# In the first batch, q and k are transposed into the MLP's two PSUM banks instead of those of the product with V

## Chip, cores and metric

The kernel runs on one core of a Trainium2 chip. The metric is the device time of one execution in microseconds (us). TensorE (PE) multiplies and transposes into PSUM, VectorE (DVE) and ScalarE (ACT) read PSUM and SBUF, GpSimd (POOL) works on SBUF, and SyncE (SP) issues the DMAs. The engines run their own lists of instructions and meet at semaphores.

## What is computed

Four batches of eight attention heads of 576 rows and 64 columns, with a causal mask and a decay that comes from the running sum of log f. Its output, 2304 rows of 512, goes through an MLP of 2048 hidden units, and that through a soft mixture of eight experts.

```python
scores = scale * q @ k.T + cum[:, None] - cum[None, :]   # causal
attn = softmax(scores)
x = (attn @ v) laid out as (2304, 512)
h = x @ w_in
x = (h * sigmoid(1.702 * h)) @ w_out
return soft_mixture_of_experts(x, phi, w1, w2)
```

## The kernel before

**Stages.** The attention of batch 0 runs alone (the first call in `run`, L375). Then the attention of batch b+1 is interleaved with the MLP of batch b, in "units" of twelve products (L1032). The MLP of the last batch and the experts close the kernel. `batch_steps` (L87 to L165) writes the order of the steps out by hand, one list for each engine; the branch `if begin` (L139 to L152) is the first batch, and covers nine slots (0 to 8). Slot 8 already scores the first head of batch 1.

**A head** passes through these steps. `qk`: six transposes on PE (L917) turn q into the upper and k into the lower 64 partitions of a PSUM area of 576 columns. ACT rounds both (L572, L574), and DVE computes what the rounding lost (L700 for q, L704 for k). `dup`: ACT and DVE copy both parts of k to the other 64 partitions (L591, L709). `score`: PE multiplies q and k into `yb` (L938, L940) in four groups, DVE adds the decay and takes the row minimum (L721), ACT takes the exponent (L580). `norm`: DVE and ACT scale by the row sums (L735 to L740, L587). `pt`: PE transposes the probabilities into `zb` (L957) in four groups, ACT and DVE split them (L597, L746). `pv_first` and `pv`: PE multiplies them with V (L981), eight products and then six, ACT and DVE add the halves of the result (L602, L752). `vsplit` splits V (L728 on DVE, L527 on POOL).

**Order in a slot of the first batch.** In slot s, PE does pt(0), pt(1) of head s-1; score groups 1, 2 of head s; qk of head s+1; pt(2); score group 3; pt(3); pv_first of head s-1; score group 0 of head s+1 (called "early"); pv of head s-1. DVE does pt(0), score 1, pt(1), score 2, qk, pt(2), score 3, dup, pt(3), V's split, norm, early, pv. Four of the slots also have a cast of MLP weights on DVE (L694).

**PSUM.** There are four pairs of banks: `mb` for the MLP, `xb` for both q and k (columns from 224) and the product with V (columns from 256), `yb` for scores, `zb` for transposed probabilities. So in `xb` the two uses exclude each other: qk waits until the product of the head before the last was read (`o_sum`, L913), and pv_first of head n waits until q and k of head n+2 were read by ACT and DVE (`k_lo`, `k_hi`, L970 to L972). `mb` stands idle through the first batch.

Of the kernel before, what the change touches and what calls it, by code (L numbers as in the profile page):

```python
# [22 lines left out]
F32 = mybir.dt.float32  # L23
F32R = mybir.dt.float32r
ALU = mybir.AluOpType
ACT = mybir.ActivationFunctionType
AX_X = mybir.AxisListType.X

P = 128
BATCH, HEADS, SEQ, DIM = 4, 8, 576, 64  # L30
# [6 lines left out]
LD = 96  # L37
# [7 lines left out]
QK_AT = 224  # L45
# [18 lines left out]
INV_SQRT_D = DIM ** -0.5  # L64
# [5 lines left out]
def wait_from(eng, sem, count):  # L70

    if not isinstance(count, int) or count > 0:
        eng.wait_ge(sem, count)
# [13 lines left out]
def batch_steps(engine, begin, heads, following, mlp):  # L87

    if not heads:
        return [(0, ("unit", u)) for u in range(UNITS)]
    units = place_units()
    steps = []  # L100
    for slot in range(0 if begin else 1, HEADS + 1):
        ahead, s = divmod(slot, HEADS)
        scoring = following or slot < HEADS
        more = following or slot + 1 < HEADS
        before = slot > 0
        gaps = iter(units[(slot - 1) * GAPS:slot * GAPS] if mlp and slot else ())

        def f(n=1):
            return [(0, u) for _ in range(n) for u in next(gaps, [])]

        def at(yes, *step):
            return [(ahead, step)] if yes else []

        def following_head(*kinds):
            n_ahead, n = divmod(slot + 1, HEADS)
            return [(n_ahead, (kind, n) if kind != "score" else (kind, n, 0)) for kind in kinds] if more else []

        def score(i):
            return at(scoring, "score", s, i)

        def pt(i):
            return at(before, "pt", s - 1, i)

        qk = following_head("qk")
        dup = following_head("dup")
        early = following_head("score")
        norm = at(scoring, "norm", s)
        end = at(scoring, "vsplit", s) + norm
        pv_first, pv = at(before, "pv_first", s - 1), at(before, "pv", s - 1)

        xs = [at(s == 0 and before, "xsplit", t) for t in range(KM)]

        early_x = xs[0] + xs[1] + xs[2]

        if begin and slot == 0:
            steps += [(0, st) for st in (("load", 0), ("qk", 0), ("dup", 0), ("score", 0, 0))
                      if st[0] != "score" or engine != "act"]
        steps += following_head("load")
        if begin:  # L139

            steps += [(0, ("weights", t)) for t in {1: (0, 1), 4: (2,), 5: (3,), 6: (4,), 7: (5,)}.get(slot, ())]
            steps += [(0, ("split", slot - 3))] if 2 < slot < 7 else []

            if engine == "pe":
                steps += pt(0) + pt(1) + score(1) + score(2) + qk + pt(2) + score(3) + pt(3) + pv_first + early + pv
            elif engine == "act":
                steps += (pt(0) + score(0) + pt(1) + score(1) + qk + pt(2) + score(2) + dup + pt(3) + score(3)
                          + norm + early_x + pv + xs[3])
            else:
                steps += (pt(0) + score(1) + pt(1) + score(2) + qk + pt(2) + score(3) + dup + pt(3)  # L150
                          + end + early + early_x + pv + xs[3])
            continue  # L152
        late = at(s != 1, "pv", s - 2)
        if engine == "pe":
            steps += (pt(0) + f() + pt(1) + f() + score(1) + score(2) + f() + pt(2) + qk + f() + score(3)
                      + f() + pt(3) + f() + early + f() + pv_first + pv + f(2))
        elif engine == "act":
            steps += (pt(0) + score(0) + f() + pt(1) + f() + score(1) + f() + pt(2) + qk + f() + score(2)
                      + dup + pt(3) + f() + score(3) + f() + norm
                      + (early_x + f() + pv + xs[3] if s == 0 else pv + f()) + f(2))  # L160
        else:
            steps += (f() + pt(0) + f() + score(1) + pt(1) + late + f() + score(2) + pt(2)
                      + qk + f() + score(3) + pt(3) + dup + f() + end + early + f()
                      + (early_x + f() + pv + xs[3] if s == 0 else f()) + f(2))
    return steps  # L165


def build(nc, q, k, v, f, w_in, w_out, phi, w1, w2, out):
    ctx = ExitStack()
    with ctx:  # L170
# [56 lines left out]
        qs = sb("qs", [P, 2, SEQ], F32R, att_mem)  # L227
        kh = sb("kh", [P, 2, SEQ], F32R, att_mem)
        kl = sb("kl", [P, 2, SEQ], F32R, att_mem)
# [54 lines left out]
        mb = pb("mb")  # L284
# [4 lines left out]
        xbf = xb[:, :, :].rearrange("p a n -> p (a n)")  # L289
        ybf = yb[:, :, :].rearrange("p a n -> p (a n)")  # L290
        qk_ps = xbf[:, QK_AT:QK_AT + SEQ]
        pv_ps = xbf[:, PV_AT:PV_AT + SEQ]


# [19 lines left out]
        k_hi = sem("k_hi")  # L314
# [18 lines left out]
        o_sum = sem("o_sum")  # L333
# [230 lines left out]
        def _(act):  # L564
# [1 line left out]
            nc.scalar.activation(logf, f_sb, ACT.Ln).then_inc(f_log, 1)  # L566

            def step(b, m, st):
                if st[0] == "qk":
                    par = st[1] % 2  # L570
                    act.wait_ge(qk_tr, b * 8 + st[1] + 1)
                    nc.scalar.activation(qs[0:64, par, :], qk_ps[0:64, :], ACT.Copy,  # L572
                                         scale=-INV_SQRT_D).then_inc(q_hi, 1)
                    nc.scalar.copy(kh[0:64, par, :], qk_ps[64:P, :]).then_inc(k_hi, 1)  # L574
                elif st[0] == "score":
                    s, par = st[1], st[1] % 2
                    for i in SCORE_ORDER[st[2]]:
# [5 lines left out]
                elif st[0] == "norm":  # L583
                    par = st[1] % 2
# [3 lines left out]
                elif st[0] == "dup":  # L588
                    n, par = b * 8 + st[1], st[1] % 2
# [79 lines left out]
        def _(dve):  # L669
# [24 lines left out]
                nc.vector.tensor_copy(hi[:, t, :], stage[:, t % 2, :]).then_inc(w_hi, 1)  # L694

            def step(b, m, st):
                if st[0] == "qk":
                    n, par = b * 8 + st[1], st[1] % 2
                    dve.wait_ge(q_hi, n + 1)
                    nc.vector.scalar_tensor_tensor(  # L700
                        out=qs[64:P, par, :], in0=qk_ps[0:64, :], scalar=-INV_SQRT_D,
                        in1=qs[0:64, par, :].bitcast(F32), op0=ALU.mult, op1=ALU.subtract).then_inc(q_lo, 1)
                    dve.wait_ge(k_hi, 2 * n + 1)
                    nc.vector.tensor_tensor(kl[0:64, par, :], qk_ps[64:P, :], kh[0:64, par, :].bitcast(F32),  # L704
                                            ALU.subtract).then_inc(k_lo, 1)
                elif st[0] == "dup":
                    par = st[1] % 2
# [194 lines left out]
        def _(pe):  # L902
# [3 lines left out]
            pe.wait_ge(phi_in, 16)  # L906

            def step(b, m, st):
                if st[0] == "qk":
                    s = st[1]  # L910
                    n = b * 8 + s
                    pe.wait_ge(qk_dma[s % 2], b * 128 + 32 * (s // 2 + 1))
                    wait_from(pe, o_sum, n - 2)  # L913
                    wait_from(pe, k_lo, n)
                    wait_from(pe, k_hi, 2 * n - 1)
                    for i in range(NLD):
                        ins = tr(qk_ps[:, LD * i:LD * i + LD],  # L917
                                 qk_in[:, s % 2, i, :, :].rearrange("p x d -> p (x d)"), ident[0:LD, 0:LD])
                    ins.then_inc(qk_tr, 1)
                elif st[0] == "score":  # L920
# [40 lines left out]
                elif st[0] in ("pv_first", "pv"):  # L961
                    s = st[1]
                    par = s % 2
                    n = b * 8 + s
                    first = st[0] == "pv_first"
                    if first:
                        pe.wait_ge(p_lo, 4 * n + 2)
                        pe.wait_ge(v_split, n + 1)
                        wait_from(pe, o_sum, n)
                        if not isinstance(n, int) or n + 2 < BATCH * HEADS:  # L970
                            pe.wait_ge(k_lo, n + 3)
                            pe.wait_ge(k_hi, 2 * n + 5)  # L972
                    else:
                        pe.wait_ge(p_lo, 4 * n + 4)
                    for q0, q1 in ((0, 256), (256, SEQ)):
                        tiles = [kt for kt in ((0, 1) if first else (2, 3, 4)) if P * kt < q1]
                        for kt in tiles:
                            lo = max(q0, P * kt)
                            at = KOFF[kt] + lo - P * kt
                            for x in (pth, ptl):  # L980
                                ins = mm(pv_ps[:, lo:q1], vs[:, par, kt, :], x[:, at:at + q1 - lo],  # L981
                                         start=(kt == 0 and x is pth), stop=(kt == (1 if q1 == 256 else 4) and x is ptl),
                                         skip_group_check=True)
                    if not first:
                        ins.then_inc(attended, 1)
                elif st[0] == "unit":
                    unit(b, m, st[1])
# [160 lines left out]
```

## Time and profile before

| | us |
|---|---|
| median of 3 runs | 829.54 |
| lowest, highest | 828.99, 830.79 |
| span of the profiled execution | 840.3 |
| that execution's own time | 842.1 |

The profiled execution spends 1.8 us outside its span, and is 12.6 us longer than the median. Busy shares over its span are 90% for PE, 65% for DVE, 47% for ACT and 36% for POOL. The granted clock in the rows (PEclk) is a share of 2.4 GHz: 1.00 is the upper level, and 0.50 the lower one of 1.2 GHz.

### The profile page before, as it was taken

How to read it: one execution, taken by the hardware profiler on the slowest of the kernel's cores; microseconds unless marked ns; L12 is line 12 of the kernel's file. 1: busy time of each engine (PE TensorE's matmuls, PEld its weight loads, DVE VectorE, ACT ScalarE, POOL GpSimd, SP SyncE). 2: the span in 40 equal slices, each digit the busy share in tenths (PEclk: the TensorE clock that was granted, in tenths of full speed). 3: DMA queues.
4: the chain of work that ended last, by engine and by line, in shares of the span. 5: the costliest groups of instructions: out<-in, count | busy, mean ns of one | idle time of the engine just before them, and what ended most of it. 6: DMA issues, size and time to landing. Idle time of an engine off the chain costs nothing.

```text
span 840.3 us, 16662 instructions
## 1 busy us (share of the span) xinstructions
PE 758.1 (90%) x5865; PEld 699.4 (83%) x5865; DVE 544.3 (65%) x1462; ACT 395.8 (47%) x935; POOL 303.2 (36%) x298
## 2 busy tenths in 40 slices
PE   3778779999999889999999899999998999996996
PEld 2667678999999789999998889998998999993552
DVE  5898967777777567777777577777774443424323
ACT  4776855555464454646464464645543222111113
POOL 0022025454554044535353063635460776620000
PEclk9987979999999689999999699999998999995995
DMA  3434312323333113333333013333320545496986
GB/s 94 97 83 96 83 38 80 93 77 92 91 96 103 45 42 89 91 92 87 86 86 103 20 51 87 93 92 85 89 74 14 175 139 181 139 354 241 376 328 226
DMA packets 96518, 96.77 MB, mean 115 GB/s; under 512 B 61296, under 2 KB 61296, under 8 KB 96432
## 3 DMA queue, kind: packets, MB, share of 16 engines
q1 hardware_dynamic: 96432, 95.66, 38.0%
q8 instruction: 50, 0.82, 0.4%
q14 instruction: 36, 0.29, 0.1%
HBM read 90.84 MB, written 4.79 MB: 114 GB/s over the span
## 4 chain that ended last, share of the span: by engine, by line
PE 62%; DVE 12%; DMA 8%; issue 7%; ACT 6%; POOL 4%; SPq 1%; ACTq 0%; DVEq 0%; POOLq 0%
PE mb L1032 36%; PE xb L981 6%; PE yb L938 5%; DMA qk_in<-in_k 5%; PE zb L957 3%; PE mb L1007 2%; DMA ring_b<-in_moe_w 2%; PE xb L917 2%; ACT prob L580 2%; DMA stage<-in_moe_w_in 2%; POOL wil L556 1%; DVE prob L740 1%; POOL wol L556 1%; PE mb L1005 1%; PE mb L1071 1%
## 5 line engine op out<-in xcount | busy, mean ns | idle before, releaser
L1032 PE MATMUL mb<-xh,wih 128*128 128x288 f32 x512 | 161.4, 315 | 8.0 <-DVE xl L757 4.3
L1032 PE MATMUL mb<-gh,woh 128*128 128x288 f32 x512 | 157.6, 308 | 1.3 <-DVE x2t L813 0.8
L1032 PE MATMUL mb<-xl,wih 128*128 128x288 f32 x512 | 152.9, 299 | 0.0
L1032 PE MATMUL mb<-xh,wil 128*128 128x288 f32 x512 | 152.8, 298 | 0.0
L1032 PE MATMUL mb<-gh,wol 128*128 128x288 f32 x512 | 150.8, 294 | 0.0
L1032 PE MATMUL mb<-gl,woh 128*128 128x288 f32 x512 | 150.8, 294 | 0.0
L539 POOL TENSOR_TENSOR gl<-hid,gh 128x288 fp32r<-128x288 f32 x128 | 112.2, 883 | 81.0 <-ACT gh L625 80.7
L556 POOL TENSOR_TENSOR wol<-stage,woh 128x512 fp32r<-128x512 f32 x64 | 82.6, 1291 | 127.5 <-DVE woh L694 127.5
L580 ACT ACTIVATE prob<-prob,m_row 64x576 f32<-64x576 f32 (+4 forms) x160 | 96.5, 604 | 54.2 <-DVE m_row L721 53.7
L806 DVE SCALAR_TENSOR_TENSOR hid<-gate,mb 128x288 f32<-128x288 f32 x128 | 57.9, 453 | 96.6 <-ACT gate L631 95.4
L556 POOL TENSOR_TENSOR wil<-stage,wih 128x512 fp32r<-128x512 f32 x64 | 82.6, 1290 | 90.3 <-DVE wih L694 90.3
L1032 PEld LDWEIGHTS mb<-xh,wih 128*128 128x128 f32 x512 | 98.7, 193 | 9.2 <-issue 4.5
L631 ACT ACTIVATE gate<-mb 128x288 f32<-128x288 f32 x128 | 52.7, 412 | 108.1 <-PE mb L1032 107.6
L1032 PEld LDWEIGHTS mb<-xl,wih 128*128 128x128 f32 x512 | 98.8, 193 | 0.0
L1032 PEld LDWEIGHTS mb<-gh,woh 128*128 128x128 f32 x512 | 96.2, 188 | 2.8 <-DVE x2t L813 1.1
L1032 PEld LDWEIGHTS mb<-xh,wil 128*128 128x128 f32 x512 | 98.2, 192 | 0.0
L1032 PEld LDWEIGHTS mb<-gl,woh 128*128 128x128 f32 x512 | 96.3, 188 | 0.0
L597 ACT CAST pth<-zb 128x512 fp32r<-128x512 f32 (+1 forms) x128 | 63.1, 493 | 70.0 <-PE zb L957 69.2
L1032 PEld LDWEIGHTS mb<-gh,wol 128*128 128x128 f32 x512 | 96.1, 188 | 0.0
L746 DVE TENSOR_TENSOR ptl<-zb,pth 128x512 fp32r<-128x512 f32 (+1 forms) x128 | 73.0, 570 | 21.6 <-ACT pth L597 20.1
L721 DVE CUSTOM_DVE_ANT_0 prob<-yb,cum_b 64x576 f32<-64x576 f32 (+4 forms) x160 | 83.5, 537 | 4.5 <-issue 4.3
L957 PE MATMUL zb<-ident,prob 128*128 128x128 f32 x480 | 77.3, 287 | 4.8 <-DVE prob L740 2.5
(142 smaller groups left out, 1425.0 us busy)
## 6 DMA issues: line engine op xcount, KB each, us to landing
stage<-in_moe_w_in SPq DMA_DIRECT2D x64, 256.0 KB, 3.3
stage<-in_moe_w_out SPq DMA_DIRECT2D x64, 256.0 KB, 2.7
ring_a<-in_moe_w SPq DMA_DIRECT2D x16, 1024.0 KB, 7.9
ring_b<-in_moe_w SPq DMA_DIRECT2D x14, 1024.0 KB, 12.0
cum_b<-cum_dram SPq DMA_DIRECT2D x32, 288.0 KB, 3.9
qk_in<-in_q SPq DMA_DIRECT2D x32, 144.0 KB, 3.1
qk_in<-in_k SPq DMA_DIRECT2D x32, 144.0 KB, 4.1
v_in<-in_v SPq DMA_DIRECT2D x32, 128.0 KB, 3.4
```

The costliest lines, as they stand in the source:

```text
L539: pool.tensor_tensor(gl[:, i % FT, HALF * (i // FT):HALF * (i // FT + 1)], hid[:, i % RING, :], gh[:, i % FT, HALF * (i // FT):HALF * (i / ...
L556: pool.tensor_tensor(lo[:, t, :], stage[:, t % 2, :], hi[:, t, :].bitcast(F32), ALU.subtract).then_inc(w_lo, 1)
L580: nc.scalar.activation(prob[0:r, par, POFF[i]:POFF[i] + w], prob[0:r, par, POFF[i]:POFF[i] + w], ACT.Exp, bias=m_row[0:r, par, i:i + 1], s ...
L597: nc.scalar.copy(pth[:, lo:hi], zb[:, c % 2, 0:hi - lo]).then_inc(p_hi, 1)
L631: nc.scalar.activation(gate[:, j % RING, :], mb[:, u % 2, 0:HALF], ACT.Tanh, scale=GATE / 2).then_inc(h_tanh, 1)
L721: nc.vector.tensor_tensor_reduce(prob[0:r, par, o:o + w], ybf[0:r, base:base + w], cum_b[0:r, par, 0:w], 1.0, 3e38, ALU.add, ALU.min, m_ro ...
L746: nc.vector.tensor_tensor(ptl[:, lo:hi], zb[:, c % 2, 0:hi - lo], pth[:, lo:hi].bitcast(F32), ALU.subtract).then_inc(p_lo, 1)
L806: nc.vector.scalar_tensor_tensor(out=hid[:, j % RING, :], in0=gate[:, j % RING, :], scalar=1.0, in1=bank[:, 0:HALF], op0=ALU.add, op1=ALU. ...
L938: mm(ybf[0:r, base + k0:base + k0 + kw], qs[:, par, P * i:P * i + r], x[:, par, k0:k0 + kw], start=not last, stop=last, skip_group_check=True)
L957: ins = tr(zb[:, c % 2, at:at + P], prob[:, par, POFF[i] + P * kt:POFF[i] + P * kt + P], swapped if back else ident)
L981: ins = mm(pv_ps[:, lo:q1], vs[:, par, kt, :], x[:, at:at + q1 - lo], start=(kt == 0 and x is pth), stop=(kt == (1 if q1 == 256 else 4) an ...
L1032: ins = mm(bank[:, 0:HALF], a[:, t, P * (j % 4):P * (j % 4) + P], x[:, t, cols], start=(i == 0), stop=(i == 11))
```

## The change

In the first batch (`begin`), the transposes of q and k go to the same columns of `mb`, under the name `qk_apart`, and ACT and DVE read them there. That qk no longer waits for `o_sum`. `pv_first` of the first batch no longer waits for `k_lo` and `k_hi`. No instruction is added or removed but waits, the order of each engine's list is unchanged, and the later batches keep both waits.

```diff
-        qk = following_head("qk")
+        qk = following_head("qk_apart" if begin else "qk")
-        pv_first, pv = at(before, "pv_first", s - 1), at(before, "pv", s - 1)
+        pv_first, pv = at(before, "pv_first", s - 1, begin), at(before, "pv", s - 1)
         if begin and slot == 0:
-            steps += [(0, st) for st in (("load", 0), ("qk", 0), ("dup", 0), ("score", 0, 0))
+            steps += [(0, st) for st in (("load", 0), ("qk_apart", 0), ("dup", 0), ("score", 0, 0))
...
+        qk_apart = mb[:, :, :].rearrange("p a n -> p (a n)")[:, QK_AT:QK_AT + SEQ]
...
-                if st[0] == "qk":
+                if st[0] in ("qk", "qk_apart"):
                     s = st[1]
                     n = b * 8 + s
+                    dst = qk_ps if st[0] == "qk" else qk_apart
                     pe.wait_ge(qk_dma[s % 2], b * 128 + 32 * (s // 2 + 1))
-                    wait_from(pe, o_sum, n - 2)
+                    if st[0] == "qk":
+                        wait_from(pe, o_sum, n - 2)
...
                         wait_from(pe, o_sum, n)
-                        if not isinstance(n, int) or n + 2 < BATCH * HEADS:
+                        if not st[2] and (not isinstance(n, int) or n + 2 < BATCH * HEADS):
                             pe.wait_ge(k_lo, n + 3)
                             pe.wait_ge(k_hi, 2 * n + 5)
```

## Rows read from the trace of the kernel before

**Rows 1.** The page's section 4: the chain that ended last, by engine.

```profile
PE 62%; DVE 12%; DMA 8%; issue 7%; ACT 6%; POOL 4%; SPq 1%; ACTq 0%; DVEq 0%; POOLq 0%
```

**Rows 2.** Stretches: length, busy us of PE, PEld, DVE, ACT, POOL, then PEclk, DMA share, GB/s.

```profile
0.00:113.00 113.00, 78.08 (x454) 68.54 (x454) 95.60 (x283) 78.54 (x175) 14.31 (x23) 0.88 0.37 88
```

**Rows 3.** Waits from 15 to 115 us: total, times, longest.

```profile
PE xb L981 <- DVE kl L704: 13.9, 8, 1.8
```

**Rows 4.** Timeline of PE: start, us, operation, count, idle before and releaser.

```profile
60.00 0.28 PE L957 MATMUL zb<-ident,prob 128*128 128x128 f32 x1
62.09 0.55 PE L981 MATMUL xb<-pth,vs 128*128 128x256 f32 x1 [1.80 <-DVE kl L704]
...
64.14 0.44 PE L938 MATMUL yb<-kh,qs 128*64 128x288 f32 x1
...
83.40 0.29 PE L957 MATMUL zb<-ident,prob 128*128 128x128 f32 x1
85.23 0.36 PE L981 MATMUL xb<-pth,vs 128*128 128x256 f32 x1 [1.54 <-DVE kl L704]
...
86.20 0.31 PE L981 MATMUL xb<-ptl,vs 128*128 128x320 f32 x1
86.78 0.32 PE L938 MATMUL yb<-kh,qs 128*64 128x288 f32 x1 [0.27 <-DVE kl L709]
...
88.25 0.28 PE L981 MATMUL xb<-ptl,vs 128*128 128x64 f32 x1
89.31 1.20 PE L957 MATMUL zb<-ident,prob 128*128 128x128 f32 x9 [0.79 <-DVE prob L740]
```

**Rows 5.** Timeline of DVE: the copy of k's low part, in six of nine slots.

```profile
31.86 0.45 DVE L709 CAST kl<-kl 64x576 fp32r<-64x576 f32 x1
...
41.78 0.45 DVE L709 CAST kl<-kl 64x576 fp32r<-64x576 f32 x1
...
62.94 0.45 DVE L709 CAST kl<-kl 64x576 fp32r<-64x576 f32 x1
...
74.28 0.46 DVE L709 CAST kl<-kl 64x576 fp32r<-64x576 f32 x1
...
86.08 0.46 DVE L709 CAST kl<-kl 64x576 fp32r<-64x576 f32 x1
...
106.33 0.45 DVE L709 CAST kl<-kl 64x576 fp32r<-64x576 f32 x1
```

**Rows 6.** Line L752 from 20 to 115 us: DVE's idle time before it, times.

```profile
  ACT olow L602: 2.1, 5
```

**Rows 7.** Timeline of DVE: the longest and the shortest of these five idle times.

```profile
67.78 0.75 DVE L752 TENSOR_TENSOR xst<-xb,olow 64x576 f32<-64x576 f32 x1 [0.98 <-ACT olow L602]
...
78.38 0.75 DVE L752 TENSOR_TENSOR xst<-xb,olow 64x576 f32<-64x576 f32 x1 [0.25 <-ACT olow L602]
```

**Rows 8.** Stretches of PE alone: length, busy us, PEclk, DMA share, GB/s.

```profile
37.80:41.20 3.40, 1.61 (x16) 1.00 0.04 8
41.20:44.60 3.40, 3.40 (x15) 0.50 0.36 85
...
61.70:68.50 6.80, 6.41 (x27) 0.50 0.42 88
68.50:75.30 6.80, 4.77 (x38) 1.00 0.26 62
75.30:82.10 6.80, 6.80 (x30) 0.50 0.59 145
```

**Rows 9.** Timeline of DVE in the slot whose transposes ran at the lower clock.

```profile
80.70 0.69 DVE L721 CUSTOM_DVE_ANT_0 prob<-yb,cum_b 128x512 f32<-128x512 f32 x1 [0.64 <-issue]
...
83.43 0.75 DVE L700 SCALAR_TENSOR_TENSOR qs<-xb,qs 64x576 fp32r<-64x576 f32 x1 [0.46 <-ACT qs L572]
```

**Rows 10.** Timeline: the weight cast on DVE, and PE's first product of the MLP.

```profile
57.25 0.41 DVE L694 CAST wih<-stage 128x512 fp32r<-128x512 f32 x1
57.58 0.68 DVE L746 TENSOR_TENSOR ptl<-zb,pth 128x512 fp32r<-128x512 f32 x1
...
114.61 0.60 PE L1032 MATMUL mb<-xh,wih 128*128 128x288 f32 x1 [4.31 <-DVE xl L757]
```

**Rows 11.** A stretch at the end of batch 1's interleaved part, all engines.

```profile
283.40:300.40 17.00, 13.82 (x65) 12.86 (x65) 6.05 (x16) 5.23 (x10) 0.00 (x0) 0.50 0.01 3
```

More of the change, by code:

```diff
@@ L568, in step @@
             def step(b, m, st):
-                if st[0] == "qk":
+                if st[0] in ("qk", "qk_apart"):
                     par = st[1] % 2
+                    src = qk_ps if st[0] == "qk" else qk_apart
                     act.wait_ge(qk_tr, b * 8 + st[1] + 1)
-                    nc.scalar.activation(qs[0:64, par, :], qk_ps[0:64, :], ACT.Copy,
+                    nc.scalar.activation(qs[0:64, par, :], src[0:64, :], ACT.Copy,
                                          scale=-INV_SQRT_D).then_inc(q_hi, 1)
-                    nc.scalar.copy(kh[0:64, par, :], qk_ps[64:P, :]).then_inc(k_hi, 1)
+                    nc.scalar.copy(kh[0:64, par, :], src[64:P, :]).then_inc(k_hi, 1)
                 elif st[0] == "score":
@@ L696, in step @@
             def step(b, m, st):
-                if st[0] == "qk":
+                if st[0] in ("qk", "qk_apart"):
                     n, par = b * 8 + st[1], st[1] % 2
+                    src = qk_ps if st[0] == "qk" else qk_apart
                     dve.wait_ge(q_hi, n + 1)
                     nc.vector.scalar_tensor_tensor(
-                        out=qs[64:P, par, :], in0=qk_ps[0:64, :], scalar=-INV_SQRT_D,
+                        out=qs[64:P, par, :], in0=src[0:64, :], scalar=-INV_SQRT_D,
                         in1=qs[0:64, par, :].bitcast(F32), op0=ALU.mult, op1=ALU.subtract).then_inc(q_lo, 1)
                     dve.wait_ge(k_hi, 2 * n + 1)
-                    nc.vector.tensor_tensor(kl[0:64, par, :], qk_ps[64:P, :], kh[0:64, par, :].bitcast(F32),
+                    nc.vector.tensor_tensor(kl[0:64, par, :], src[64:P, :], kh[0:64, par, :].bitcast(F32),
                                             ALU.subtract).then_inc(k_lo, 1)
@@ L908, in step @@
             def step(b, m, st):
-                if st[0] == "qk":
+                if st[0] in ("qk", "qk_apart"):
                     s = st[1]
                     n = b * 8 + s
+                    dst = qk_ps if st[0] == "qk" else qk_apart
                     pe.wait_ge(qk_dma[s % 2], b * 128 + 32 * (s // 2 + 1))
-                    wait_from(pe, o_sum, n - 2)
+                    if st[0] == "qk":
+                        wait_from(pe, o_sum, n - 2)
                     wait_from(pe, k_lo, n)
@@ L916, in step @@
                     for i in range(NLD):
-                        ins = tr(qk_ps[:, LD * i:LD * i + LD],
+                        ins = tr(dst[:, LD * i:LD * i + LD],
                                  qk_in[:, s % 2, i, :, :].rearrange("p x d -> p (x d)"), ident[0:LD, 0:LD])
```

## The prediction

> **What bounds the kernel now.** I read the chain of the whole span first: PE carries 62% of it [rows 1], so over the kernel a saved PE stall is worth something. But the change touches only the first batch, and that stage has other limits: of its 113 us PE is busy 78.1 and DVE 95.6 [rows 2]. Next come the waits of the stage. PE stood still 13.9 us in eight places before the first product with V, until DVE had read k (L704) [rows 3]. This is the very wait that the change takes away, 1.8 us a slot at the most. The question is how much of these 13.9 us sets the pace.
>
> DVE's copy L709, once a slot, gives the period. From 31.86 to 106.33 seven periods took 74.47 us, 10.64 us each. The shortest is 41.78 - 31.86 = 9.92 us [rows 5]. In it DVE hardly paused, so I take 9.92 as the floor that DVE's own list sets. Four of the seven periods hold a weight cast too, which moves the next operation by 57.58 - 57.25 = 0.33 us [rows 10], 1.3 us in all. So the seven floors are 7 x 9.92 + 1.3 = 70.8 us, and 74.47 - 70.8 = 3.7 us are what PE (or a chain through PE) costs DVE in this stage. That is the ceiling for the direct gain, against 13.9 us of removed PE waiting: the rest of the wait lies beside DVE's work.
>
> Where do the 3.7 us sit? DVE waited before it could add up the product with V (L752) 2.1 us in five slots [rows 6], 0.98 at the worst and 0.25 at the least [rows 7]. The remaining 1.6 us are mostly in one period, 74.28 to 86.08, which took 11.80 us [rows 5], 1.5 us over 9.92 + 0.33: there DVE waited 0.64 us for score group 1 and 0.46 us for the transposed q [rows 9]. The same stretch, 75.3 to 82.1, shows the granted clock at 0.50, PE busy throughout [rows 8].
>
> **The change, part by part.**
>
> *Transposes into the other banks.* Same six transposes and the same reads by ACT and DVE, in other columns of another tensor. I cost this at nothing; nothing else touches `mb` before the first MLP unit at 114.61 [rows 10], and by then early's own waits stand for all reads of q and k.
>
> *The wait of qk for `o_sum`.* The sum it waits for is DVE's L752, as at 67.78 [rows 7], which ends before the next slot's pt and score work on PE; PE shows no idle time before L917 there. Removing it: 0.
>
> *The wait of pv_first for `k_lo` and `k_hi`.* pv_first can follow pt(3) at once. In the slot at 60.00 it would start at about 60.3 instead of 62.09 [rows 4], 1.8 us earlier. What is late next is "early", which needs DVE's dup: dup starts at 86.08 and early at 86.78, 0.70 later [rows 4, 5]. So early starts at dup + 0.70: in the slot with dup at 62.94 that is 63.64 instead of 64.14, 0.5 us earlier, and in the slot at 86.08 nothing changes, as early waits for dup there already [rows 4]. pv, ACT's L602 and DVE's L752 follow early. At an unchanged clock the gain is thus 0.5 of the 0.98 us, nothing of the 0.25 (the slot at 74.28, early waits for dup there too), and a part of the other three stalls, which share 2.1 - 0.98 - 0.25 = 0.9 us; in slots like that of 62.94 all, in slots like that of 86.08 nothing. I take two thirds, 0.6. Sum: 0.5 + 0.6 = 1.1 us, with ends of 0.5 (the three not at all) and 2.1 (all five).
>
> *Slot 8.* After it PE waits 4.31 us for DVE's xl (L757) [rows 10]; that chain hangs on DVE's own order, and pv_first's start doesn't move it: 0. Everything after begins earlier or later by what the stage gains or loses, as PE is busy there; I take that shift as passed on whole. SP's and POOL's queues are not passed by any moved step; the loads follow transposes (`qk_tr`) whose time shifts with the rest.
>
> *PE's clock.* This is the part with an unknown price. Now PE idles 1.54 to 1.8 us, and then has pv_first, early and pv to do nearly in one piece. Afterwards a slot at the full clock looks like this, from the rows of 83.40 to 89.31 [rows 4]: pt(3) ends at 83.69, pv_first takes 86.51 - 85.23 = 1.28 us and ends at 84.97, then PE idles until 86.78 (1.8 us; where the dup comes later, up to 2.1), works until 88.53 (1.75 us) and idles again 0.78 us until the normalized probabilities are there at 89.31. So the stall is not gone. It moves behind pv_first, and comes to lie directly before early, pv, and the pt(0), pt(1) and score group 1 that follow.
>
> The clock followed such stalls: it is 1.00 until 41.2 with PE busy 1.61 of 3.40 us and 0.50 just after, back at 44.6 after PE was busy throughout. In the slot at 62.09 it was 0.50 from 61.7 to 68.5, and from 75.3 to 82.1 again [rows 8]. What matters is which work the low stretch meets. The one from 41.2 met pv_first, early and pv, beside DVE's normalization, and cost DVE little. The one from 75.3 met pt, score 1 and 2 and cost 1.5 us (above). After the change pv_first is already done when the low stretch comes; early and pv at half clock take about 3 us (from 64.14 to pv's end near 67.1 [rows 4, 7]), or else PE idles between pv and pt(0), and the low stretch reaches further into pt and score 1. I price a slot with transposes and score 1 at the low clock at 1.5 us over the floor, one in which it meets early and pv alone at 0.5. With four slots of the first kind and three of the second the stage pays 4 x 1.5 + 3 x 0.5 = 7.5 us, instead of the 3.7 of now: 3.8 us more. Bounds: all seven of the second kind, 3.5 us, no change; all seven of the first kind, 10.5 us, 6.8 more.
>
> The Trainium skill speaks against the change as well: "TensorE: Matmul & The Clock Gate", section "A second HAM failure mode: psum-queue depth-cycling", says that short pauses between groups of matmuls can make the clock swing between its two levels, and that the throughput then suffers from the re-throttling. The stretches above show this swing in this kernel. The page gives no price, so the sum stands as it is.
>
> **How it stands to the median.** The profiled execution is 12.6 us over the median. A part of that is a low stretch elsewhere, such as 283.4 to 300.4 with the clock at 0.50 [rows 11]; the first batch can't hold it, having only 3.7 us over its floors. I apply differences to the median, 829.54.
>
> **The rivals.**
>
> 1. *The clock turns on the transposes (slower; my forecast).* 829.54 + 3.8 = 833.4 us, between 831.2 and 837. For it: the stall remains, 1.8 to 2.1 us in one piece plus 0.78, in every slot, and [rows 9] shows the price. Against it: in the slot at 85.23 the stall of 1.54 us was followed by no fall. It decides from about three more slots of the dear kind: each costs 1.0 us more than one of the other, the direct gain is 1.1, and 1.1 + 1.66 us must be lost to be slower by over 0.2%.
>
> 2. *The clock falls where it falls now, the gain is the direct one (same).* 829.54 - 1.1 = 828.4 us, with ends from 2.1 gained to some 1.6 lost. For it: [rows 6, 7]; DVE's list is unchanged and is the floor.
>
> 3. *The low stretches miss the critical work (faster).* With PE's pv_first always early, both 2.1 us of L752's stalls and the 1.5 us of the slot at 74.28 go: 829.54 - 3.6 = 825.9 at best, and 827 as its middle. For it: pv_first in the shadow at full clock leaves DVE a whole slack; against it: some low stretch must come and hit nothing.
>
> 4. *The change does nothing at all*: the wait for `o_sum` in pv_first or the split of V comes in its place. V's split (L728) is long done and `o_sum` too, so PE isn't held; this would give 829.5 and goes into rival 2.
>
> **How the numbers follow.** Chances: clock rival 0.42, unchanged clock 0.34, no low stretches 0.24. Within 0.2% (1.66 us, about what a measurement of this kernel can tell from no change) is the second case: faster 0.24, same 0.34, slower 0.42. The predicted time is that of the first, 833.4 us. As cases of both signs hold much, the range reaches from 826.8 (leaving out the lower half of the third case) to 836.5 (leaving out the tail of the first); the forecast's own range is 831.2 to 837.
>
> **What would show it.** PE's wait for L704 before L981 gone (13.9 us to 0), and a new one before L938 for L709 of about 2 us a slot: steps right. DVE's stall before L752 near 0: direct gain right. The period of L709 tells all: mean under 10.4 us means rival 3, near 10.5 rival 2, over 10.9 rival 1, with DVE's waits before score 1 (L721) in several slots and PEclk 0.50 over the L957 of nine transposes. I am wrong if the clock stays up or if its falls keep to pv. If the stage moves one way and the total another, the time outside the first batch, with low stretches of its own, decides.

## The result, and the profile after

| | before | after |
|---|---|---|
| median, us | 833.90 | 839.53 |
| runs, lowest to highest | 18, 828.93 to 839.19 | 18, 835.52 to 846.05 |
| ratio to before, 95% interval | | 1.0071 (1.0047 to 1.0094) |
| profiled execution, span | 842.1, 840.3 | 839.31, 837.5 |

The change makes the kernel 0.7% slower, some 5.6 to 5.9 us. The kernel before has a new median. The 829.54 us ahead of the prediction was that of three runs. They are among the 18 of the table, where they lie in the lower third, and the median of all 18 is 833.90.

The two profiled executions seem to contradict this, as the span of after is shorter. But most of a span's spread lies behind the first batch, where long low stretches of the clock such as [rows 11] come and go. PE's first product of the MLP starts at 114.61 us before [rows 10] and at 119.67 after. So the profiled execution of after was 5.1 us late there, and 7.9 us shorter from there to its end, where the two kernels have the same instructions. The first batch alone shows the change. The copy L709 of before is L712 of after, and begins in its nine slots at (timeline of DVE of the kernel after; start, duration, operation):

```profile
20.58 0.46 DVE L712 CAST kl<-kl 64x576 fp32r<-64x576 f32 x1
...
31.57 0.46 DVE L712 CAST kl<-kl 64x576 fp32r<-64x576 f32 x1
...
43.78 0.45 DVE L712 CAST kl<-kl 64x576 fp32r<-64x576 f32 x1
...
55.04 0.46 DVE L712 CAST kl<-kl 64x576 fp32r<-64x576 f32 x1
...
67.26 0.45 DVE L712 CAST kl<-kl 64x576 fp32r<-64x576 f32 x1
...
77.66 0.45 DVE L712 CAST kl<-kl 64x576 fp32r<-64x576 f32 x1
...
89.25 0.45 DVE L712 CAST kl<-kl 64x576 fp32r<-64x576 f32 x1
...
101.46 0.45 DVE L712 CAST kl<-kl 64x576 fp32r<-64x576 f32 x1
...
111.40 0.45 DVE L712 CAST kl<-kl 64x576 fp32r<-64x576 f32 x1
```

From the second to the last that is 111.40 - 31.57 = 79.8 us, against 106.33 - 31.86 = 74.5 us [rows 5]: 5.4 us more in seven periods, a mean of 11.40 us instead of 10.64. This is as large as the whole loss, within its interval. Three of the periods are of 12.2 us.

Who waited for whom from 15 to 120 us (total, times, longest; kernel after). The first line is where [rows 3] went, the last where [rows 6] went:

```profile
PE yb L943 <- DVE kl L712: 19.4, 9, 2.9
...
DVE prob L724 <- issue: 6.9, 11, 1.4
...
DVE qs L703 <- ACT qs L574: 4.1, 6, 0.9
...
DVE xst L755 <- ACT olow L604: 0.5, 1, 0.5
```

PE no longer waits ahead of the product with V (L986). It waits ahead of the next score product (L943) instead, once a slot. DVE's stall for the product with V shrank from 2.1 to 0.5 us. Its stalls for the scores (L724) grew from 3.8 to 6.9 us, and those for the transposed q (L703) from 1.7 to 4.1 us; before, these were L721 and L700:

```profile
DVE prob L721 <- issue: 3.8, 5, 1.4
...
DVE qs L700 <- ACT qs L572: 1.7, 3, 0.9
```

One slot shows the order of things (kernel after, PE's timeline, and DVE's below it):

```profile
32.29 0.32 PE L943 MATMUL yb<-kh,qs 128*64 128x288 f32 x1 [2.13 <-DVE kl L712]
34.81 2.18 PE L962 MATMUL zb<-ident,prob 128*128 128x128 f32 x9 [0.51 <-DVE prob L743]
```

```profile
36.58 0.69 DVE L749 TENSOR_TENSOR ptl<-zb,pth 128x512 fp32r<-128x512 f32 x1 [0.47 <-ACT pth L599]
37.99 0.69 DVE L724 CUSTOM_DVE_ANT_0 prob<-yb,cum_b 128x512 f32<-128x512 f32 x1 [0.72 <-issue]
39.49 0.55 DVE L724 CUSTOM_DVE_ANT_0 prob<-yb,cum_b 128x384 f32<-128x384 f32 x1 [0.20 <-issue]
41.13 0.75 DVE L703 SCALAR_TENSOR_TENSOR qs<-mb,qs 64x576 fp32r<-64x576 f32 x1 [0.88 <-ACT qs L574]
```

After 2.13 us of rest PE does early and pv, rests 0.51 us, and then needs 2.18 us for nine transposes that take 1.20 us at the full clock [rows 4]. DVE then waits 0.47 + 0.72 + 0.20 + 0.88 = 2.3 us. The granted clock of these stretches (length, busy us of PE, PEclk, DMA share, GB/s; kernel after):

```profile
31.60:33.60 2.00, 1.31 (x9) 0.99 0.25 99
33.60:40.40 6.80, 6.29 (x30) 0.50 0.35 83
40.40:47.20 6.80, 4.00 (x31) 1.00 0.17 48
47.20:50.60 3.40, 3.40 (x15) 0.50 0.54 121
50.60:57.40 6.80, 4.74 (x39) 1.00 0.15 36
57.40:64.20 6.80, 6.00 (x28) 0.50 0.53 114
```

The low stretches, 1.2 GHz, begin at 33.6, 47.2 and 57.4: 1.3 us after PE's stall ended (32.29), and in the next two slots close to the nine transposes, so that these meet it nearly whole. Before, they began at 41.2 and 61.7, and met pv_first first [rows 8].

### The profile page after: what moved, and what is told of

It is laid out like the page before. It is cut to its first block, busy times and chain, and to the rows that moved or that the text cites. A ratio compares the mean times of both kernels' runs of the same rounds, so it can differ in the third digit from the quotient of the medians.

```text
span 837.5 us, 16647 instructions
## 1 busy us (share of the span) xinstructions
PE 750.7 (90%) x5865; PEld 696.5 (83%) x5865; DVE 544.5 (65%) x1462; ACT 396.3 (47%) x935; POOL 303.9 (36%) x298
## 4 chain that ended last, share of the span: by engine, by line
PE 63%; DVE 10%; ACT 7%; issue 7%; DMA 7%; POOL 3%; SPq 2%; ACTq 0%; DVEq 0%; POOLq 0%
PE mb L1037 39%; PE yb L943 5%; PE zb L962 4%; PE xb L986 4%; DMA qk_in<-in_k 4%; DVE prob L743 2%; ACT prob L582 2%; PE mb L1012 2%; DMA ring_b<-in_moe_w 2%; PE xb L922 2%; POOL wol L557 1%; SPq L423 1%; PE yb L945 1%; PE mb L1010 1%; ACT pth L599 1%
## 5 line engine op out<-in xcount | busy, mean ns | idle before, releaser
L943 PE MATMUL yb<-kh,qs 128*64 128x288 f32 (+2 forms) x192 | 69.1, 364 | 28.5 <-DVE kl L712 26.7
L724 DVE CUSTOM_DVE_ANT_0 prob<-yb,cum_b 64x576 f32<-64x576 f32 (+4 forms) x160 | 83.5, 537 | 8.0 <-issue 7.8
## 6 DMA issues: line engine op xcount, KB each, us to landing
ring_b<-in_moe_w SPq DMA_DIRECT2D x14, 1024.0 KB, 12.2
```

The lines of the kernel that those rows point to most:

```text
L724: nc.vector.tensor_tensor_reduce(prob[0:r, par, o:o + w], ybf[0:r, base:base + w], cum_b[0:r, par, 0:w], 1.0, 3e38, ALU.add, ALU.min, m_ro ...
L943: mm(ybf[0:r, base + k0:base + k0 + kw], qs[:, par, P * i:P * i + r], x[:, par, k0:k0 + kw], start=not last, stop=last, skip_group_check=True)
```

## Experiments

Twelve runs, each against the kernel before on the same chip. x10 has the kernel of x5 and x11 that of the change. The theory: the change moves PE's stall to behind pv_first, and what is lost is the low clock that follows it and now meets transposes and scores. Rivals: the new banks or the earlier qk cost the time; DVE, ACT or the order of work cost it; only the length of one stall counts, or all idle time of PE.

The table has the mean of the last seven periods of DVE's kl copy and PEclk from 32 to 102 us, both in the one profiled execution. The next column is the granted clock of the whole span, averaged over the executions that went into the ratio, with that of the kernel before beside it in brackets. The last is the time.

| kernel | mean period | PEclk 32 to 102 | mean clock (before) | ratio to before (95%) |
| --- | --- | --- | --- | --- |
| before | 10.64 | 0.83 |  |  |
| the change | 11.40 | 0.78 | 0.938 | 1.0071 (1.0047 to 1.0094) |
| x1 banks only, wait kept | 10.70 | 0.85 | 0.942 (0.945) | 0.9981 (0.9950 to 1.0012) |
| x2 wait only, o_sum kept | 11.57 | 0.80 | 0.937 (0.945) | 1.0062 (1.0032 to 1.0092) |
| x3 change, both stretches filled | 10.14 | 1.00 | 0.959 (0.945) | 1.0012 (0.9976 to 1.0048) |
| x4 wait kept, stall filled | 10.14 | 1.00 | 0.960 (0.945) | 0.9984 (0.9951 to 1.0016) |
| x5 pv_first waits for q_lo | 10.32 | 0.98 | 0.954 (0.944) | 0.9960 (0.9927 to 0.9993) |
| x6 change, 14 dummies | 10.14 | 1.00 | 0.955 (0.944) | 0.9963 (0.9929 to 0.9998) |
| x7 as x4, borders filled | 10.14 | 1.00 | 0.961 (0.944) | 1.0015 (0.9977 to 1.0053) |
| x8 before, borders filled | 10.67 | 0.83 | 0.950 (0.944) | 1.0038 (1.0005 to 1.0071) |
| x9 second half waits for q_lo | 11.48 | 0.80 | 0.941 (0.946) | 1.0071 (1.0033 to 1.0110) |
| x10 = x5 again | 10.14 | 1.00 | 0.953 (0.946) | 1.0008 (0.9978 to 1.0038) |
| x11 = the change again | 11.34 | 0.82 | 0.937 (0.946) | 1.0080 (1.0048 to 1.0112) |
| x12 change, 7 dummies | 11.04 | 0.85 | 0.953 (0.946) | 0.9978 (0.9935 to 1.0020) |

**x1: the banks alone.**

```diff
-                        if not st[2] and (not isinstance(n, int) or n + 2 < BATCH * HEADS):
+                        if not isinstance(n, int) or n + 2 < BATCH * HEADS:
```

> q and k in the MLP's banks, without the wait of qk for o_sum, but pv_first of the first batch waits for k_lo and k_hi as before. Clock theory (the loss comes from where PE's stall lies, and from what the low clock meets after it): as the kernel before within 0.2%, mean period of DVE's kl copy about 10.6 us, PE's wait of 1.5 to 1.8 us back before L986. Rival theory (the banks themselves cost: reading q and k in mb while xb is written, or qk started earlier): slower by 0.5 to 0.7% as the full change.

No slower than the kernel before (at most 0.1%, by the interval), with its period. The banks and the dropped `o_sum` don't carry the loss.

**x2: the dropped waits of pv_first alone** (the banks must be apart for it).

```diff
-                    if st[0] == "qk":
-                        wait_from(pe, o_sum, n - 2)
+                    wait_from(pe, o_sum, n - 2)
```

> The full change but for one part: qk still waits for o_sum. Clock theory: o_sum was never waited for in the rows, so this is as slow as the full change, 0.5 to 0.9% over the kernel before, mean period 11.2 to 11.5 us. Rival theory (the earlier qk matters): as the kernel before within 0.2%.

As slow as the full change, with a mean period of 11.57 us, slightly above the 11.2 to 11.5 expected. x1 and x2 together put the loss on the waits of pv_first.

**x3 and x4: dummy products where PE stood still.** x3 is the full change with 14 behind pv_first and 6 behind pv; x4 keeps pv_first's wait (as x1) and puts 12 ahead of pv_first, behind waits for `p_lo` and `o_sum`, and 6 behind pv. The results are never read. The diff shown is x3's, without the line that places the two steps in PE's list:

```diff
+                elif st[0] == "fill":
+                    for _ in range((14, 6)[st[1]]):
+                        mm((xb, mb)[st[1]][:, 0, 0:256], ident_r[:, :], pth[:, 0:256], start=True, stop=True,
+                           skip_group_check=True)
```

> The full change, with dummy products (128x256, results never read) in PE's two idle stretches of each slot of the first batch: 14 behind pv_first into free columns of xb, 6 behind pv into mb. They add work and no wait. Clock theory: the granted clock stays near 1.00 through the stage, the mean period falls from 11.4 to 9.9 to 10.2 us, and the time to 3 to 4.5 us (0.4 to 0.5%) under the kernel before. Rival theory (DVE, ACT or the order cost the time, not the clock): added PE work changes nothing or makes it slower still, 0.7% or more over the kernel before.

> Banks apart, pv_first waits for k_lo and k_hi as before, and PE's stall ahead of it is filled with 12 dummy products into xb's free columns, 6 more behind pv. Clock theory: the clock stays up, DVE's stalls before L755 and score 1 go, mean period 9.9 to 10.3 us against 10.6, time 0.2 to 0.45% under the kernel before. Rival theory: no better than the kernel before.

The stage did what the clock theory said: from 32 to 102 us (all engines: busy us of PE, PEld, DVE, ACT, POOL, then PEclk, DMA share, GB/s) the two kernels show

```profile
32.00:102.00 70.00, 65.22 (x501) 59.22 (x500) 67.18 (x207) 56.29 (x131) 11.20 (x11) 1.00 0.35 90
```

```profile
32.00:102.00 70.00, 64.98 (x485) 57.30 (x484) 67.21 (x204) 56.30 (x131) 11.21 (x11) 1.00 0.37 90
```

while in the same stretch the full change has

```profile
32.00:102.00 70.00, 53.88 (x312) 48.86 (x312) 59.42 (x179) 49.74 (x116) 10.33 (x10) 0.78 0.32 79
```

PE does 11 us more work, and DVE gets through 207 instructions instead of 179: more work on PE made the stage shorter, 71.0 us for the seven periods instead of 79.8. So neither DVE's nor ACT's own work nor the order cost the time. A second reading of the pair: with the clock up, seven periods take 71.01 us without pv_first's wait (x3) and 70.99 us with it (x4). At the full clock the removed wait is worth nothing.

The total fell less than expected: x3 came to 1.0012, where 0.995 to 0.996 was forecast, and x4 to 0.9984, at the upper end of its 0.9955 to 0.998. The stage saves 3.5 us, 0.42%, against the kernel before. x3's interval ends at 0.9976 and leaves that out; x4's holds it, but holds 1 as well. See the end of this part.

**x6: the long stall filled alone.** As x3, without the 6 dummies behind pv.

> The full change with the 14 dummy products behind pv_first alone, so that the 0.8 us idle stretch behind pv stays. Clock theory with the long stall as the cause: clock up, mean period 10.1 us, as with both stretches filled. If the short stretch matters as well, low stretches of 3.4 us remain in some slots and the mean period is 10.5 or more.

Clock 1.00, period 10.14. The 0.8 us rest behind pv does no harm by itself.

**x5 and x10: the stall cut in two, with no work added.**

```diff
+                        if st[2]:
+                            pe.wait_ge(q_lo, n + 3)
                         if not st[2] and (not isinstance(n, int) or n + 2 < BATCH * HEADS):
```

> The full change, but pv_first of the first batch waits for q_lo (DVE's L703), 0.8 us before k_lo. So PE's stall is cut in two: some 1.0 us before pv_first and some 1.1 us before early. Clock theory: periods between those of the kernel before (10.6 us) and of the full change (11.4): about 11.0, time 0.2 to 0.6% over the kernel before; what matters is when the low clock comes. If only the single stall's length counts, with both pieces under 1.3 us the clock stays up, the mean period is 10.1 and the time 0.3 to 0.5% under the kernel before.

The expectation left two outcomes open, and in the profiled execution the second came: the clock stays up. In x5 it does so from 38.9 us on; in x10, the same kernel, it never falls between 15 and 105 us:

> The kernel in which pv_first of the first batch waits for q_lo, once more. Clock theory: again no low stretch after the first two slots, mean period 10.2 us, time 0.2 to 0.6% under the kernel before, and 0.8 to 1.2% under the full change in this call. Rival (the first such run was luck of the clock): 0.5% over the kernel before.

```profile
48.52 0.35 PE L943 MATMUL yb<-kh,qs 128*128 128x256 f32 x1 [0.23 <-DVE ptl L749]
50.09 0.36 PE L988 MATMUL xb<-pth,vs 128*128 128x256 f32 x1 [0.91 <-DVE qs L703]
52.55 0.32 PE L943 MATMUL yb<-kh,qs 128*64 128x288 f32 x1 [1.18 <-DVE kl L712]
55.07 1.20 PE L962 MATMUL zb<-ident,prob 128*128 128x128 f32 x9 [0.78 <-DVE prob L743]
```

```profile
32.00:102.00 70.00, 50.39 (x364) 43.49 (x364) 67.25 (x203) 56.32 (x132) 11.19 (x11) 1.00 0.37 90
```

These are PE's timeline of x10 in one slot (start, duration, operation, idle time before it and its releaser), and under it the stretch from 32 to 102 us of the same kernel. PE rests 0.23 + 0.91 + 1.18 + 0.78 = 3.1 us in this slot, and is busy only 50.39 of 70 us, less than in any other kernel here, yet the clock is at 2.4 GHz throughout. The nine transposes take 1.20 us again.

Two limits. First, each of the two profiles caught the execution with the highest clock of its twelve. x10's has 0.960, and the mean is 0.953. x3 and x4, whose stage had no low stretch, average 0.959 and 0.960, and the kernel before 0.945. So on the mean the half wait wins back about half of the clock that filling wins. That suggests low stretches in the stage in other executions of this kernel, which no profile here shows. Second, the first slots of x5 show such a fall, behind rests of 0.64 and 1.18 us:

```profile
30.62 0.36 PE L988 MATMUL xb<-pth,vs 128*128 128x256 f32 x1 [0.64 <-DVE qs L703]
33.08 0.32 PE L943 MATMUL yb<-kh,qs 128*64 128x288 f32 x1 [1.18 <-DVE kl L712]
35.60 2.18 PE L962 MATMUL zb<-ident,prob 128*128 128x128 f32 x9 [0.79 <-DVE prob L743]
```

Against the change the half wait is clearly faster: the median of x10 is 831.45 us, that of x11 839.28. Against the kernel before it isn't settled. x10's ratio of 1.0008 misses the forecast of 0.2% faster or more, while x5's interval lies wholly under 1.

**x9: the same waits, cut unevenly.**

```diff
                     for q0, q1 in ((0, 256), (256, SEQ)):
+                        if first and st[2] and q0:
+                            pe.wait_ge(q_lo, n + 3)
```

> The full change, but the second four of pv_first's eight products wait for q_lo (DVE's L703). The same waits' total as with all eight held there, but in pieces of about 0.4 and 1.7 us instead of 0.9 and 1.2. If the length of the longest stall in one piece decides whether the clock falls, it falls as in the kernel before (1.8 us): mean period 10.5 to 11.2 us, time 0 to 0.5% over the kernel before. If PE's total idle time in the slot decides, it does as the even split: mean period 10.1, 0.4% under.

```profile
52.45 0.42 PE L988 MATMUL xb<-pth,vs 128*128 128x320 f32 x1 [0.40 <-DVE qs L703]
...
55.00 0.47 PE L943 MATMUL yb<-kh,qs 128*64 128x288 f32 x1 [1.70 <-DVE kl L712]
```

This is PE's timeline of x9. The stalls are 0.40 and 1.70 us, 2.10 in all, as against 0.91 + 1.18 = 2.09 in x10. Only two slots show both pieces; in the others the products wait for nothing ahead of the 1.70 us, so that PE rests less there than in x10. This kernel is as slow as the change all the same, with a period of 11.48 and low stretches in most slots; the product at 55.00 already runs at half clock (0.47 us instead of 0.32). So it isn't the sum of the rests that decides. That the longest piece does is what x9 and x10 suggest, but x5's first slots and x12 (below) don't bear it out. The range expected for the period ended at 11.2, too low.

**x11: the change again.**

> The full change, beside the others. Clock theory: mean period 11.2 to 11.6 us, 0.5 to 0.9% over the kernel before, low stretches in every slot but one or two.

As expected.

**x12: half the dummies.**

> The full change with 7 dummy products behind pv_first instead of 14: the stall of 2.1 us becomes one of about 1.3. If the longest piece decides, the clock stays up, mean period 10.1 to 10.2 us, 0.3 to 0.5% under the kernel before; if any stall counts, low stretches in a third of the slots or more and 10.6 us.

Between the two. Four slots of x12 in PE's timeline (the profiled execution, at 838.34 us, was slower than the median of 833.37):

```profile
33.18 0.32 PE L943 MATMUL yb<-kh,qs 128*64 128x288 f32 x1 [1.22 <-DVE kl L712]
35.70 2.18 PE L962 MATMUL zb<-ident,prob 128*128 128x128 f32 x9 [0.79 <-DVE prob L743]
...
44.41 0.32 PE L943 MATMUL yb<-kh,qs 128*64 128x288 f32 x1 [1.23 <-DVE kl L712]
46.93 1.20 PE L962 MATMUL zb<-ident,prob 128*128 128x128 f32 x9 [0.78 <-DVE prob L743]
...
54.79 0.31 PE L943 MATMUL yb<-kh,qs 128*64 128x288 f32 x1 [1.50 <-DVE kl L712]
57.31 2.18 PE L962 MATMUL zb<-ident,prob 128*128 128x128 f32 x9 [0.56 <-DVE prob L743]
...
100.51 0.32 PE L943 MATMUL yb<-kh,qs 128*64 128x288 f32 x1 [1.49 <-DVE kl L712]
103.03 1.20 PE L962 MATMUL zb<-ident,prob 128*128 128x128 f32 x9 [0.78 <-DVE prob L743]
```

A rest of 1.22 us was followed by transposes at half clock and one of 1.23 by transposes at the full clock; one of 1.50 by half clock and one of 1.49 by the full clock. So the length of the single rest doesn't decide either. What does, beside length and sum, no run here settles.

The period of 11.04 is over both expectations. The time, 0.9978, is open in both directions.

**x7 and x8: dummies at the borders of the batches.** 16 products of 128x288 ahead of the first MLP unit of each batch, and the unit's wait for its weights ahead of them; x7 on x4, x8 on the kernel before.

> As the run that filled the stall ahead of pv_first and behind pv (banks apart, wait kept), and in addition 16 dummy products (128x288) ahead of the first MLP unit of every batch, in the 4.3 us in which PE waits for xl (L760). Clock theory: PEclk is 1.00 at the first units instead of 0.50, saving about 1.5 us at each of four borders: 0.8 to 1.2% under the kernel before. Rival (the stalls at the borders are not what lowers the clock there, or the fillers delay the unit): same as the kernel before within 0.3%.

> The kernel before with only the 16 dummy products ahead of the first MLP unit of every batch. Clock theory: 0.4 to 0.8% under the kernel before, with the first batch's periods unchanged at 10.6 us. Rival: same within 0.3%, or slower if the fillers hold the first unit back.

Both missed: x7 at 1.0015 (0.9977 to 1.0053), x8 at 1.0038 (1.0005 to 1.0071). At the first border the clock did stay up (109 to 119 us, PE alone: kernel before, then x8):

```profile
109.00:119.00 10.00, 5.69 (x29) 0.67 0.09 23
```

```profile
109.00:119.00 10.00, 7.91 (x57) 0.95 0.11 30
```

But only the first border has a stall of 4.3 us. In the kernel before, PE waits ahead of no other first unit; its longest wait ahead of any unit from 120 to 700 us is 1.3 us. So at the other three borders the sixteen products came on top (PE's timeline of x8):

```profile
293.14 4.19 PE L1022 MATMUL mb<-wih 128*128 128x288 f32 x16
...
470.63 2.35 PE L1022 MATMUL mb<-wih 128*128 128x288 f32 x16
...
640.24 3.39 PE L1022 MATMUL mb<-wih 128*128 128x288 f32 x16
```

These are 9.9 us of added work, two of the three stretches wholly or partly at the low clock. That they are the loss of 0.4% was not tried by itself.

**What stays open.** Five kernels (x3, x4, x5, x6, x10) cut, in their profiled executions, the stage by 2.3 to 3.5 us against the kernel before, 0.3 to 0.4% of the total. The intervals of x5 and x6 lie under 1. Those of the other three include 1, and those of x3 and x10 leave out a gain of 0.4%. Behind the ninth kl copy the rest of the profiled spans lasts from 717.9 us (x5) to 734.0 us (before), a scatter far over the gain. Whether part of the gain is given back there, or the scatter hides it, these runs don't tell.

The second open point is what makes the clock fall after a rest. Rests of nearly the same length came out both ways in x12, and the kernel of x5 and x10 differs from one execution to the next.

## Why the prediction was right or wrong

**Right: direction and mechanism.** The likeliest case, at 0.42, was slower by the clock. The wait for L704 went, the new one of about 2 us before the score product came (19.4 us in nine places, the first of them before any product with V), DVE's stall before the sum shrank, and the period passed the 10.9 us that was named as the mark of that case.

**Wrong: the time, outside the range.** Two steps failed. The first is "how it stands to the median": the differences were applied to 829.54 us, a median of three runs from 828.99 to 830.79. The range took the narrow spread of three runs for that of the kernel, which over 18 runs goes from 828.93 to 839.19, median 833.90. That the three lay low together was bad luck, but a fourth time, the profiled 842.1 us, was at hand and showed the spread. This base carries 4.4 us of the miss of 6.1 us. From 833.90 the forecast of 3.8 us more would have been 837.7, and the range, moved by as much, would have held the result.

The second is the term "four slots at 1.5 and three at 0.5", 7.5 us over the floors. In the rows of after it is 79.8 - 70.8 = 9.0 us, against the same periods of x10, at the full clock: three of 12.2 us are 2.1 to 2.3 us over, and one of 11.6 is 1.5 over. Of the other three one is 0.9 us over and two are at 0. So the number of dear slots, four, came out as chosen, and the two prices didn't: 2.0 us on the mean instead of 1.5, and 0.3 instead of 0.5. The price of 1.5 us came from one slot of before [rows 9], and that slot was kind in two ways: it had a weight cast, which covered a part of the wait, and its low stretch ended at 82.1, just as the transposes of q began (81.94 us) [rows 8]. In after, DVE waited 0.47 us for pth and 0.88 us for the transposed q as well, where the sample has none and 0.46.

**The direct gain.** It was put at 1.1 us at an unchanged clock. At the full clock it is 0.0 (x3 against x4, 71.01 and 70.99 us). The stalls before L752 from which it was taken [rows 6, 7] were themselves the work of the low clock, as x10 shows, where DVE has no idle time before that line though early and pv begin at the same place in the slot as in a fast slot of before. So the ceiling of 3.7 us was not the price of the wait but of the clock: x4 keeps the wait and loses the 3.5 us. The prediction also counts the gain unevenly. Its sum over the floors has no term for it, while the condition of rival 1, "about three more slots of the dear kind", takes it off; by the sum alone two dear slots are enough (3.5 + 2 x 1.0 = 5.5 us, against 3.7 + 1.66).

**The floors** held: 70.8 us were estimated for seven periods, and x3, x4, x6 and x10 show 71.0.

**The other parts** held: the banks and the `o_sum` wait at 0 (x1), slot 8 at 0 (from the last kl copy to the first MLP product it is 8.3 us in both), the stage's loss passed on whole (the first MLP product starts 5.1 us later in the profiled executions, and the time rose by 5.6). For a gain in the stage that isn't shown (x3, x10).

**The rule of the Trainium skill** ("TensorE: Matmul & The Clock Gate", "A second HAM failure mode: psum-queue depth-cycling"), that pauses between groups of matmuls can make the clock swing, agrees with the trace of after: five low stretches from 33.6 to 98.4 us. The profiled execution of x10 shows that pauses needn't bring it: it had 0.23, 0.91, 1.18 and 0.78 us in a slot, more in the sum, and no swing in the stage.

## What to carry to other kernels

Before taking a wait off TensorE, ask where the rest goes that it held, and what runs just behind it; if another engine sets the period, the wait is worth nothing and its place can cost. Where rests can't be avoided, try to cut them into even pieces before filling them with dummy work: one wait moved by 0.8 us, with nothing added, took back what the change had cost, though not surely more. One profile is one execution: before taking its clock for the kernel's, compare it with the mean granted clock of many executions. And take the spread of the kernel from many runs before giving a range.

## What the runs showed of the hardware that was not expected

Rests of PE placed otherwise gave another clock. With stalls of 0.91 and 1.18 us (x10) the profiled stage never fell to 1.2 GHz; with one of 1.70 us, in two slots behind one of 0.40 (x9), it fell in most slots. Over the executions of the table the granted clock was 0.953 against 0.941. PE's busy share didn't foretell it: x9 was busy for 54.98 of 70 us, more than the 50.39 of x10, at a mean PEclk of 0.80. Nor did the length of one rest: in x12 1.22 us was followed by a fall and 1.49 us was not. The stretch of x9 from 32 to 102 us:

```profile
32.00:102.00 70.00, 54.98 (x322) 48.80 (x323) 60.81 (x185) 50.84 (x118) 11.18 (x11) 0.80 0.33 82
```
